# Choosing an expert's threshold by 32 x 32 transposes and a one-column product, and the last expert without a search

### What is the reference?

```python
N, D, E, F = (9984, 256, 8, 1024)
cap = N // E                                   # 1248
logits = x @ w_gate                            # x: result of the first mixture
order = np.argsort(-logits.flatten())
for idx in order:
    tok, e = (int(idx) // E, int(idx) % E)
    if assigned[tok] >= 0 or counts[e] >= cap:
        continue
    assigned[tok] = e
    counts[e] += 1
for e in range(E):
    mask = assigned == e
    h = np.maximum(x[mask] @ w1[e], 0.0)
    out[mask] = h @ w2[e]
```

### Which lines change?

In rounds 0 to 7 the spread no longer forms a 120-column operand. The counts of 32 partitions are transposed as a 32 x 32 block on VectorE, so that the 15 thresholds lie on 15 partitions; they are added over the 4 groups, compared with the room left in each expert, and reduced to one bf16 flag per threshold. A bf16 product with ones (15 rows, one column) counts the flags on all partitions, and the digit is one scaled read of that count. For the last expert (s = 7) rounds 0 to 7 are left out of all engines; its threshold is set to a constant below every open score, and only the ninth count stays.

```diff
+LOWEST = -1.5e38
...
+        def hops_after(s, r):
+
+            return s * ROUNDS + (r + 1 if s < E - 1 else 1)
...
         def select_experts(v):
             link(v, v.tensor_tensor(w8a, w8a, bc_c(rank8[:, :]), ALU.mult))
-            v.tensor_tensor(remd[SCH], rem[SCH], remsel, ALU.mult)
             link(v, v.tensor_reduce(chc, w8a, AX.X, ALU.max))
-            v.tensor_reduce(remneg[SCH], remd[SCH], AX.X, ALU.add)
...
         def select_spread(v, s, r):
...
             if r < DIGITS:
-                v.scalar_tensor_tensor(spr[SCH], cnt_e, remneg[SCH], own, ALU.add, ALU.mult).then_inc(s_spr, 1)
+                link(v, v.transpose(cntT[SCH, :], cnt[SCH, :]))
+                link(v, v.tensor_reduce(reached[JS], cntT[JS].rearrange("p (c e) -> p e c", c=GRP), AX.X, ALU.add))
+                link(v, v.tensor_tensor(reached[JS], reached[JS], rem[JS], ALU.is_ge))
+                v.tensor_reduce(flag[JS, 0:1], reached[JS], AX.X, ALU.max).then_inc(s_spr, 1)
...
         def select_digit(v, s, r):
 
-            v.wait_ge(s_tot, s * ROUNDS + r + 1)
-            link(v, v.tensor_reduce(most, ps[:, 7, 0:E * NTH].rearrange("p (e j) -> p j e", e=E), AX.X, ALU.max))
-            link(v, v.tensor_scalar(jst, most, 0.0, float(1 << (28 - 4 * r)), ALU.is_ge, ALU.mult))
-            link(v, v.tensor_reduce(js, jst, AX.X, ALU.add))
+            v.wait_ge(s_tot, hops_after(s, r))
             if r == 0:
-                link(v, v.tensor_scalar(bxa, js, -float(1 << 31), None, ALU.add))
+                link(v, v.tensor_scalar(bxa, ps[:, 7, 0:1], float(1 << 28), -float(1 << 31), ALU.mult, ALU.add))
...
             else:
-                link(v, v.tensor_copy(jsi, js))
+                link(v, v.tensor_scalar(jsi, ps[:, 7, 0:1], float(1 << (28 - 4 * r)), None, ALU.mult))
                 link(v, v.tensor_tensor(bx, bx, jsi, ALU.bitwise_xor))
 
-        def select_above(v):
-
+        def select_above(v, rest=False):
+
+            if rest:
+                link(v, v.memset(bx.bitcast(F32), LOWEST))
...
             def select_total(s, r):
-                n = NTH if r < DIGITS else 2
-                pe.wait_ge(s_spr, s * ROUNDS + r + 1)
-                pe.matmul(ps[:, 7, 0:E * n], ones[SCH, :], spr[SCH, :, 0:n],
-                          start=True, stop=True).then_inc(s_tot, 1)
+                pe.wait_ge(s_spr, hops_after(s, r))
+                if r < DIGITS:
+                    pe.matmul(ps[:, 7, 0:1], onesb[JS, :], flag[JS, 0:1], start=True, stop=True).then_inc(s_tot, 1)
+                else:
+                    pe.matmul(ps[:, 7, 0:2 * E], ones[SCH, :], spr[SCH, :, :], start=True, stop=True).then_inc(s_tot, 1)
...
-                    if hops and n % 3 == 0:
+                    if hops and n % 3 == 0 and k + 1 < E - 1:
                         select_count(k + 1, n // 3)
                     hidden2(k, n)
-                    if hops and n % 3 == 0:
+                    if hops and n % 3 == 0 and k + 1 < E - 1:
                         select_total(k + 1, n // 3)
...
+            v.memset(onesb, 1.0).then_inc(s_ini, 1)
+            v.memset(cnt, 0.0).then_inc(s_ini, 1)
...
-                    select_spread(v, s, r)
+                    if s < E - 1:
+                        select_spread(v, s, r)
...
-                    select_digit(v, s, r)
-                    if r < DIGITS - 1:
-                        select_compare(v, r + 1)
+                    if s < E - 1:
+                        select_digit(v, s, r)
+                        if r < DIGITS - 1:
+                            select_compare(v, r + 1)
...
-                select_above(v)
+                select_above(v, s == E - 1)
...
-                select_compare(v, 0)
+                if s + 1 < E - 1:
+                    select_compare(v, 0)
```

More of the change, by code:

```diff
@@ L130, in tables @@
     digit = np.arange(1, NTH + 1, dtype=np.int64)
-    search = np.zeros((P, DIGITS * NTH + E), np.uint32)
+    search = np.zeros((P, DIGITS * NTH), np.uint32)
     first = digit << 28
@@ L135, in tables @@
         search[:, r * NTH:(r + 1) * NTH] = digit << (28 - 4 * r)
-    search[:, DIGITS * NTH:] = (-1.0 * np.eye(P, E)).astype(np.float32).view(np.uint32)
     t["search"] = search.view(np.float32)
@@ L314, in build @@
         b0 += P * LP // 2 + NTP * QT // 2
-        search = carve(region_b, b0, DIGITS * NTH + E)
-        b0 += DIGITS * NTH + E
+        search = carve(region_b, b0, DIGITS * NTH)
+        b0 += DIGITS * NTH
         assert b0 <= RB, b0
@@ L429, in build @@
         th = rc(NTH).bitcast(I32)
-        most = rc(NTH)
-        jst = rc(NTH)
-        js = rc(1)
         jsi = rc(1).bitcast(I32)
         prod = rc(GRP * NTH)
[L435 to L438, removed]
+        cnt = rc(GRP * E)
+        cntT = rc(GRP * E)
+        spr = rc(E * 2).rearrange("p (e j) -> p e j", e=E)
+        reached = rc(E)
+        flag = rc(1).bitcast(BF16)
+        onesb = rc(P // 2).bitcast(BF16)
         over = rc(E)
@@ L560, in build @@
         selE = fold[SCH, 0:E]
-        remsel = search[SCH, DIGITS * NTH:]
+        JS = slice(0, NTH)
         searchi = search[:, 0:DIGITS * NTH].bitcast(I32)
         n_ch = [0]
+        def hops_after(s, r):
+            return s * ROUNDS + (r + 1 if s < E - 1 else 1)
         def link(v, ins):
@@ L602, in select_spread @@
             n = NTH if r < DIGITS else 2
-            v.wait_ge(s_cnt2, s * ROUNDS + r + 1)
+            v.wait_ge(s_cnt2, hops_after(s, r))
             link(v, v.tensor_tensor(prod[SCH, 0:GRP * n].rearrange("p (c j) -> p c j", c=GRP),
@@ L608, in select_spread @@
                                     AX.X, ALU.add))
-            cnt_e = cnt[SCH, 0:n].unsqueeze(1).to_broadcast([GRP * E, E, n])
-            own = selE.unsqueeze(2).to_broadcast([GRP * E, E, n])
             if r < DIGITS:
-                v.scalar_tensor_tensor(spr[SCH], cnt_e, remneg[SCH], own, ALU.add, ALU.mult).then_inc(s_spr, 1)
-            else:
-                v.tensor_tensor(spr[SCH, :, 0:n], cnt_e, own, ALU.mult).then_inc(s_spr, 1)
+                link(v, v.transpose(cntT[SCH, :], cnt[SCH, :]))
+                link(v, v.tensor_reduce(reached[JS], cntT[JS].rearrange("p (c e) -> p e c", c=GRP), AX.X, ALU.add))
+                link(v, v.tensor_tensor(reached[JS], reached[JS], rem[JS], ALU.is_ge))
+                v.tensor_reduce(flag[JS, 0:1], reached[JS], AX.X, ALU.max).then_inc(s_spr, 1)
+            else:
+                cnt_e = cnt[SCH, 0:n].unsqueeze(1).to_broadcast([GRP * E, E, n])
+                own = selE.unsqueeze(2).to_broadcast([GRP * E, E, n])
+                v.tensor_tensor(spr[SCH], cnt_e, own, ALU.mult).then_inc(s_spr, 1)
         def select_digit(v, s, r):
-            v.wait_ge(s_tot, s * ROUNDS + r + 1)
-            link(v, v.tensor_reduce(most, ps[:, 7, 0:E * NTH].rearrange("p (e j) -> p j e", e=E), AX.X, ALU.max))
-            link(v, v.tensor_scalar(jst, most, 0.0, float(1 << (28 - 4 * r)), ALU.is_ge, ALU.mult))
-            link(v, v.tensor_reduce(js, jst, AX.X, ALU.add))
+            v.wait_ge(s_tot, hops_after(s, r))
             if r == 0:
-                link(v, v.tensor_scalar(bxa, js, -float(1 << 31), None, ALU.add))
+                link(v, v.tensor_scalar(bxa, ps[:, 7, 0:1], float(1 << 28), -float(1 << 31), ALU.mult, ALU.add))
                 link(v, v.tensor_scalar(bxs, bxa, 31, 0x7FFFFFFF, ALU.arith_shift_right, ALU.bitwise_and))
@@ L638, in select_expert @@
         def select_expert(v, s):
-            v.wait_ge(s_tot, s * ROUNDS + ROUNDS)
+            v.wait_ge(s_tot, hops_after(s, DIGITS))
             final = ps[:, 7, 0:2 * E].rearrange("p (e j) -> p j e", e=E)
@@ L1186, in select_count @@
                 n = NTH if r < DIGITS else 2
-                pe.wait_ge(s_ge, s * ROUNDS + r + 1)
+                pe.wait_ge(s_ge, hops_after(s, r))
                 for g in range(NTP // GRP):
@@ L1722, in _ @@
             v.tensor_copy(iotaq, iota128[:, 0:QT].unsqueeze(2).to_broadcast([P, QT, NTP])).then_inc(s_ini, 1)
-            v.wait_ge(s_ini, 9)
+            v.wait_ge(s_ini, 11)
             v.memset(keep2[:, 1, 0:1], 0.0).then_inc(s_ini, 1)
@@ L1735, in _ @@
             v.tensor_scalar(val[:, :], tails[:, 0:NT, 0], 0.0, None, ALU.is_gt).then_inc(s_ini, 1)
-            v.wait_ge(s_ini, 11)
+            v.wait_ge(s_ini, 13)
             def rows_low(k, q):
```

### Where does the old version spend its time?

The page is one execution under the profiler, slowest core; times in us unless marked ns, Lnnn a source line. Parts: engine busy times, 40 slices in busy tenths (PEclk is TensorE's granted clock), DMA queues, the critical chain, the costliest instruction groups (busy, mean ns, idle before and its releaser), DMA issues.

```text
span 1822.7 us, 36229 instructions
## 1 busy us (share of the span) xinstructions
PE 1628.5 (89%) x13004; PEld 1490.6 (82%) x13004; DVE 1152.2 (63%) x2361; ACT 679.4 (37%) x1322; POOL 482.3 (26%) x441
## 2 busy tenths in 40 slices
PE   2999999994799999999999933898989899989898
PEld 1788889883399999999999923797979787879798
DVE  1464445225576766766677657869696969696951
ACT  0223333121066666666666600323232322222231
POOL 1111111100143444434444202031314140405042
PEclk7899999775599999999999955999998999899999
DMA  7667654645044444444444402020202021111110
GB/s 230 197 183 230 214 177 125 190 138 185 16 131 124 131 139 132 134 122 133 139 132 135 111 6 66 10 82 24 84 22 87 30 82 52 56 53 56 49 58 29
DMA packets 117290, 195.55 MB, mean 107 GB/s; under 512 B 16014, under 2 KB 94479, under 8 KB 113143
## 3 DMA queue, kind: packets, MB, share of 16 engines
q1 hardware_dynamic: 96134, 142.36, 24.5%
q0 software_dynamic: 21056, 51.80, 10.5%
HBM read 139.93 MB, written 54.19 MB: 107 GB/s over the span
## 4 chain that ended last, share of the span: by engine, by line
PE 76%; DVE 18%; DMA 3%; issue 2%; SPq 1%; ACT 0%; POOLq 0%; POOL 0%; DVEq 0%
PE ps L1170 15%; PE ps L1151 15%; PE ps L1246 10%; PE ps L1014 6%; PE ps L1232 5%; DVE region_b L598 5%; PE ps L1189 3%; PE ps L1209 3%; PE ps L1038 2%; PE ps L988 2%; PE ps L1086 2%; PE ps L1024 2%; PE ps L999 2%; PE ps L1126 2%; PE ps L1059 2%
## 5 line engine op out<-in xcount | busy, mean ns | idle before, releaser
L957 POOL DMA_INDIRECT region_b<-rows_after_moe,rows_of_expert x80 | 98.5, 1231 | 539.7 <-DVE rows_of_expert L698 517.8
L942 POOL DMA_INDIRECT region_a<-rows_mixed,rows_of_tile_now x92 | 138.0, 1499 | 374.4 <-DVE rows_of_tile_now L1676 267.7
L1170 PE MATMUL ps<-tile_w_high,tile_hidden_high 128*128 128x264 f32 x736 | 212.7, 289 | 0.0
L1151 PE MATMUL ps<-tile_x_high,tile_w_high 128*128 128x256 f32 x736 | 209.2, 284 | 1.7 <-issue 1.7
L1151 PE MATMUL ps<-tile_x_low,tile_w_high 128*128 128x256 f32 x736 | 209.1, 284 | 0.0
L1151 PE MATMUL ps<-tile_x_high,tile_w_low 128*128 128x256 f32 x736 | 209.0, 284 | 0.0
L1170 PE MATMUL ps<-tile_w_low,tile_hidden_high 128*128 128x264 f32 x736 | 208.8, 284 | 0.0
L1170 PE MATMUL ps<-tile_w_high,tile_hidden_low 128*128 128x264 f32 x736 | 208.5, 283 | 0.0
L1246 PE MATMUL ps<-expert_w_high,hidden_high 128*128 128x256 f32 (+1 forms) x640 | 191.9, 300 | 0.0
L1693 DVE TENSOR_TENSOR tile_w_low<-region_a,tile_w_high 128x1024 fp32r<-128x1024 f32 x92 | 114.3, 1242 | 119.1 <-ACT tile_w_high L1377 119.0
L1246 PE MATMUL ps<-expert_w_low,hidden_high 128*128 128x256 f32 (+1 forms) x640 | 185.8, 290 | 0.0
(11 more groups left out here) (228 smaller groups left out, 4076.5 us busy)
## 6 DMA issues: line engine op xcount, KB each, us to landing
region_a<-in_moe_w SPq DMA_DIRECT2D x46, 1024.0 KB, 5.4
region_c<-in_moe_w SPq DMA_DIRECT2D x16, 1024.0 KB, 6.2
rows_after_moe<-region_a SPq DMA_DIRECT2D x46, 260.0 KB
region_b<-stage_out SPq DMA_DIRECT2D x80, 128.0 KB, 3.0
stage_out<-region_a POOLq DMA_DIRECT2D x80, 128.0 KB, 3.3
region_a<-in_moe_w POOLq DMA_DIRECT2D x8, 1024.0 KB, 7.0
region_b<-in_moe_w SPq DMA_DIRECT2D x8, 1024.0 KB, 12.1
stage_out<-region_b SPq DMA_DIRECT2D x24, 320.0 KB
```

The source lines that it names most:

```text
L942: pool.indirect_dma_start(xs[:, s, :], None, rows1, bass.IndirectOffsetOnAxis(ap=idx_now[:, s:s + 1], axis=0), bounds_check=TP * GC, oob_i ...
L957: pool.indirect_dma_start(xg[0:m, q, :], None, rows2, bass.IndirectOffsetOnAxis(ap=list_i[0:m, q:q + 1], axis=0), bounds_check=NT * P - 1, ...
L1151: last = pe.matmul(ps[:, 1 + f // 2, f % 2 * TR:(f % 2 + 1) * TR], w[:, k, f * P:(f + 1) * P], x[:, k, :], start=(n == 0), stop=(n == len( ...
L1170: last = pe.matmul(ps[:, 5 + s, 0:DG], h[:, f, s * P:(s + 1) * P], w[:, f, :], start=(f + n == 0), stop=(f == KF - 1 and n == 2))
```

### How long did it take before?

| what | value |
|---|---|
| time, median of 3 executions | 1828.13 us (1821.31 to 1828.85) |
| time of the profiled execution | 1824.66 us |
| its span | 1822.7 us |
| PE busy | 1628.5 us (89%) |
| DVE busy | 1152.2 us (63%) |
| ACT busy | 679.4 us (37%) |
| POOL busy | 482.3 us (26%) |
| chain of waits, by engine | PE 76%, DVE 18%, DMA 3%, issue 2% |
| granted clock, mean | 0.921 of full speed |

### Faster or slower?

Run time went down by 2.5%.

The changed kernel takes 1782.8 us (median; 1779.8 to 1788.69), the kernel before 1827.86 us. The ratio is 0.9752, with a 95% interval from 0.9725 to 0.9779: 45 us faster. The profiled execution took 1779.8 us and its span is 1777.8 us, 44.9 us under the span of before.

What follows compares the result with a forecast made beforehand. The prediction took search and hidden blocks as one loop through VectorE and TensorE, VectorE without slack in most rounds. Savings of 5, 17 and 15 us sum to 37 us, from about 1827 to 1790 us, range 1775 to 1805 us.

Steps and rivals of the forecast that it cites:

- The last search: Hidden stage of expert 6's network: without the search woven into it, 47.8 us falls to 30 to 31 us, 17 us less.
- The first search: Search standing alone, all on the path: about 0.6 us less a round, or 5 us over 8 rounds.
- the balance of a round: First search: old product, totals read and three small operations go; four small operations and one-column product come; about 0.6 us saved.
- The six woven searches: Searches run among hidden blocks, 48 rounds of about 6 us: 0.3 us less a round, about 15 us.
- VectorE has no slack there: Woven rounds: in most of them VectorE has no slack; it keeps eight small operations a round, only cheaper ones.
- TensorE would hide part of the product: Woven rounds: part of what the cheaper product saves lies behind hidden blocks; no separate size given.
- The forecast delay of TensorE by the longer spread: Woven rounds: the longer spread delays TensorE's next hidden block a little; no separate size given.
- The way to the other side: Transpose and tests on 15 partitions cost 1 us more a round over 56 rounds: about 1846 us; slower, chance 0.02.

### Why was the prediction right, and where its sizes were off?

The forecast was 1790 us, from 1775 to 1805 us, 37 us less than before as the sum of three terms; measured were 1782.8 us. The main cause of the 45 us is that the search for the threshold, which sets the pace alone ahead of the first network and together with the hidden blocks in the networks behind it, has less on its path: 26 us from a shorter search round (6.8 us in the first search, 19.5 us in the six that are woven into hidden blocks) and 17.7 us from the one search that is gone. With the last search left out alone the kernel was 18.8 us faster; with the new rounds alone, in all eight searches, it was 29.1 us faster. So the mechanism was right; the three terms together were 7 us too low.

**The last search, 17 us forecast.** Right: the hidden stage of network 6 fell from 47.76 to 30.11 us, 17.7 us. The step was to read the stage's price without a search from the last network, whose hidden blocks took 29.4 us. What was relieved did not come back behind it to any extent: the kernel that only left out this search had a result stage 1.0 us longer there, at a lower clock (0.92 instead of 0.96).

**The first search, 5 us forecast.** The mechanism was right, the size was low: 6.8 us, 0.85 us a round where 0.6 us had been taken. The step that was off is the balance of a round. The prediction took off 0.33 and 0.28 us, three small operations and most of an old product of about 0.8 us, and put in four small operations of 0.15 to 0.2 us each and a new product of 0.2 to 0.3 us. With the old product taken off in full, and the small operations priced alike on both sides, these terms come to 0.9 to 1.1 us; they reach 0.6 us only where the new product is paid twice, once inside "most of". A fifth new operation, the scaled read of the count, 0.17 us, was left out. Measured in the chain of waits, VectorE lost 1.16 us and gained 0.90 us, and the product went from 0.79 to 0.19 us. With a product of the old size added back, the first search was 4.8 us longer, 8 x 0.60 us.

**The six woven searches, 15 us forecast.** Right in kind, low in size: 19.5 us, 0.41 us a round where 0.3 us had been taken. The prediction's reading that VectorE has no slack there is shown: a second transpose in each round, 0.22 us with its link, made the stage 1.9 us longer, all of its 8 x 0.22 us. That TensorE would hide part of the product is shown too: an fp32 product of the old size, 2.5 us more TensorE work a stage, made it only 0.8 us longer. Of the nine small operations that a round has on VectorE before and after (the prediction counted eight), five were exchanged, and they took 2.4 us less a stage. If work taken away counts as much as work added, 2.4 us on VectorE and 0.8 us for the product make the 3.2 us of a stage; no run took the two away one by one. By this count the 0.3 us forecast is what VectorE alone gave, and the 0.1 us a round of the product is what it lacked. The forecast delay of TensorE by the longer spread is there as a wait, not as a known cost: in the hidden stage of network 3 TensorE was idle for 0.7 us ahead of the one-column products and for 0.0 us ahead of the old ones, and no run tells what that added.

**What the sum left out.** The seven result stages, from which the change takes only a few small operations of VectorE, were together 3.2 us shorter in the profiled execution. Their length goes with the granted clock: in the kernels before and after 39.0 us at 1.00, 40.0 to 40.3 us at 0.96, 40.8 to 41.2 us at 0.92 and 42.0 us at 0.88. The stretch ahead of the selection was 2.5 us longer and nearly took it back. Neither is put down to the change: across the traces of the kernels before and after and of four variants, result stages from 39.0 to 42.3 us stand behind hidden stages of every kind. That the two nearly cancel is luck.

**The way to the other side**, that the transpose and the tests on 15 partitions cost 1 us more a round, did not come: the four operations took 0.70 us together, 0.15 to 0.20 us each.

### What carries over to other kernels?

Where two engines hand a small result back and forth, count the operations on the way of one round and where each engine has slack; the same fp32 product, added back, cost 0.60 us a round where the search stood alone and 0.1 us where hidden blocks ran beside it. Part of that gap is the clock: the product added 0.60 us to TensorE's busy time a round in the first search, at a granted clock of 0.50, and 0.31 us among the hidden blocks, at 1.00. A 0.2 us operation on the engine without slack was paid in full in both. Reduce the counts to one flag per candidate before the product rather than after it, so that one column is enough. And before making a search cheaper, ask whether the last one has anything left to decide: the eighth expert takes what remains, and leaving its search out was the largest saving of any one stage.

### What did the runs show of the hardware that had not been expected?

The one-column product gains less from TensorE's higher clock than the wide fp32 product does. These are groups of the kernel after with an unused fp32 product of the old size (32 x 120) put ahead of the one-column product in every round; TensorE in its first search, where the granted clock was 0.50 (1.2 GHz), columns: busy us, mean ns | idle us ahead and what ended it:

```profile
L1201 PE MATMUL ps<-ones 32*128 32x120 f32 x16 | 6.2, 489 | 11.3 <-DVE region_c L614 11.3
L1202 PE MATMUL ps<-region_c 15*128 15x1 bf16 x8 | 1.6, 206 | 0.0
```

and in a woven stage, where it was 1.00 (2.4 GHz):

```profile
L1201 PE MATMUL ps<-ones 32*128 32x120 f32 x16 | 3.8, 318 | 0.7
...
L1202 PE MATMUL ps<-region_c 15*128 15x1 bf16 x8 | 1.3, 163 | 0.0
```

In the kernel after, with no fp32 product ahead of it, the one-column product had a median of 180 ns at 0.50 and 173 ns at 1.00, and so hardly changes. The Trainium skill, "TensorE: Matmul & The Clock Gate", section "Single matmul latency", gives for a single bf16 product of N columns (219 + N)/1.2 ns at the lower clock and (398 + N)/2.4 ns at the upper; for N = 1 that makes an estimate of 183 and 166 ns. The trace agrees within some 4% (180 and 173 ns), though its product contracts over 15 rows and not over the 128 that the page has.

The clock can fall in a result stage after a short wait of TensorE, and does not always. Windows of the kernel after, the result stage of network 5 and then that of network 6, each around a wait of TensorE for VectorE ahead of the list products; columns: stretch and its length, busy us of TensorE, its weight load, VectorE, ScalarE, GpSimd (with the number of instructions), granted clock, DMA share, GB/s:

```profile
1610.00:1614.00 4.00, 3.53 (x30) 3.32 (x28) 3.83 (x9) 0.40 (x2) 0.00 (x0) 1.00 1.01 354
1614.00:1619.00 5.00, 4.56 (x50) 4.46 (x51) 4.93 (x6) 0.00 (x0) 0.00 (x0) 0.81 0.02 7
1619.00:1623.30 4.30, 4.30 (x31) 4.21 (x31) 2.52 (x3) 0.38 (x1) 0.00 (x0) 0.50 0.00 0
1623.30:1628.00 4.70, 4.70 (x59) 4.66 (x59) 0.00 (x0) 0.39 (x1) 0.00 (x0) 0.93 0.02 3
...
1681.00:1685.00 4.00, 3.61 (x31) 3.41 (x29) 3.83 (x10) 0.49 (x2) 0.00 (x0) 1.00 1.05 371
1685.00:1690.00 5.00, 4.49 (x55) 4.45 (x55) 4.93 (x6) 0.00 (x0) 0.00 (x0) 1.00 0.01 3
1690.00:1694.00 4.00, 4.00 (x47) 3.96 (x46) 2.59 (x3) 0.39 (x1) 0.00 (x0) 1.00 0.01 4
```

In both, TensorE was idle once for about 0.9 us, ending near 1614.4 and 1685.5 us, and then busy. In network 5 the clock fell to 0.50 (1.2 GHz) at about 1617 us and came back at about 1624 us (windows of 1 us), and 15 result products took 3.39 us instead of 1.86 us; in network 6 it stayed at 1.00. Why it fell in the one and not in the other was not tried.
